# Denominator, |h| and the copies of the turned x2 placed anew on GpSimd, ScalarE and VectorE

## The edit

The iteration table of the routing is spread over more iterations, and route_parts and route_star are each cut into two. ACT copies the turned x2 for groups 0 to 2, ahead of the logits in the same iteration; VectorE still does it for the last group. In the iterations after an attention row ACT takes |h| before g's high half, and POOL the denominator before g's low half. The 1e-9 is added to the row sums by ACT (pair_eps) behind the exponentials, and no more by VectorE. VectorE takes its tail step before it normalizes a pair. In iteration 34 ACT empties y ahead of the reciprocal. The split of the weights takes block 17 ahead of block 16.

```diff
--- before.py
+++ after.py
@@ -44,8 +44,9 @@
 CHUNK = KD * P
 W_CHUNKS = 2 * FB
 SPLIT_FIRST = 14
-SPLIT_ORDER = [*range(SPLIT_FIRST), *range(FB, FB + 5), FB - 2, *range(FB + 5, FB + 9), FB - 1, *range(FB + 9, W_CHUNKS)]
-SPLIT_LATE = {5: FB - 2, 9: FB - 1}
+SPLIT_ORDER = [*range(SPLIT_FIRST), FB + 1, FB, *range(FB + 2, FB + 6), FB - 2, *range(FB + 6, FB + 11), FB - 1,
+               *range(FB + 11, W_CHUNKS)]
+SPLIT_LATE = {6: FB - 2, 11: FB - 1}
 STAGES = 4
 SPARE = 4
 ZW = 192
@@ -72,13 +73,13 @@
 
 TAIL_AT = FB + LAG
 TAIL_END = 13
-TAIL_OF = {18: (0, 0), 20: (0, 1), 22: (0, 2), 24: (0, 4), 26: (0, 6), 30: (0, 9), 33: (0, 11),
+TAIL_OF = {18: (0, 0), 20: (0, 1), 22: (0, 2), 24: (0, 4), 26: (0, 6), 30: (0, 9), 32: (0, 11),
            35: (1, 0), 36: (1, 1), 38: (1, 2), 40: (1, 3), 41: (1, 4), 43: (1, 6), 46: (1, 9), 49: (1, 11)}
 TAIL_OF.update({2 * FB + TAIL_AT + n: (2, n) for n in range(TAIL_END)})
 LATE_OF = {22: (0, 3)}
-NEXT_OF = {24: (0, [4]), 26: (0, [5, 7]), 28: (0, [8]), 30: (0, [9]), 32: (0, [10]),
-           41: (1, [4]), 43: (1, [5]), 44: (1, [7, 8]), 46: (1, [12]), 47: (1, [9, 10])}
-NEXT_OF.update({2 * FB + TAIL_AT + n: (2, [n]) for n in range(TAIL_END)})
+NEXT_OF = {24: (0, [4]), 26: (0, [5, 7]), 28: (0, [8]), 29: (0, [9]), 30: (0, [10, 14]),
+           41: (1, [4]), 42: (1, [5]), 43: (1, [7]), 44: (1, [8]), 45: (1, [12, 13]), 46: (1, [9]), 47: (1, [10]), 48: (1, [14])}
+NEXT_OF.update({2 * FB + TAIL_AT + n: (2, [n, 14] if n == 10 else [n]) for n in range(TAIL_END)})
 OUT_AT = {TAIL_AT + g * FB: g for g in range(ALL - 1)}
 STAR_AT = 3 * FB - 1
 STAR_ROWS_AT = 3 * FB + 2
@@ -372,6 +373,11 @@
             return out_bank(s)[:, 2 * P:2 * P + QT].unsqueeze(1), slice(r, r + 1), new, cols
         return turned[:, 0:2 * QT].rearrange("p (r q) -> p r q", r=2), slice(r, r + 2), new, cols
 
+    def flat(t, u):
+
+        m = steps_of(u)[0] % PROBS
+        return t[0:QT, m:m + 2].rearrange("p m h -> p (m h)")
+
     def sem(name):
         return nc.alloc_semaphore(name)
 
@@ -402,7 +408,6 @@
     exp_ready = sem("exp_ready")
     eps_made = sem("eps_made")
     sum_ready = sem("sum_ready")
-    eps_ready = sem("eps_ready")
     inv_ready = sem("inv_ready")
     p_ready = sem("p_ready")
     invt_ready = sem("invt_ready")
@@ -756,18 +761,16 @@
         for s in range(SPLIT_FIRST):
             weight_high(s)
             weight_low(s)
-        weight_low(FB)
         weight_high(FB + 1)
         weight_low(FB + 1)
+        weight_low(FB)
         pool.wait_ge(coef_ready, 3)
 
         for i in range(NI):
             if 3 <= i <= FB:
                 weight_low(FB + i - 1)
-            if quick(i):
-                g_low(i - 1)
             denominator(i)
-            if i >= 1 and not quick(i):
+            if i >= 1:
                 g_low(i - 1)
             if i in SPLIT_LATE:
                 weight_high(SPLIT_LATE[i])
@@ -1232,6 +1235,13 @@
             nc.scalar.activation(row_eps[0:QT, s % PROBS], row_sum[0:QT, s % PROBS], ACT.Identity,
                                  bias=coef[0:QT, C_EPS:C_EPS + 1]).then_inc(sum_ready, 1)
 
+        def pair_eps(u):
+            s = steps_of(u)[0]
+
+            act.wait_ge(exp_ready, s + 2)
+            nc.scalar.activation(flat(row_eps, u), flat(row_sum, u), ACT.Identity,
+                                 bias=coef[0:QT, C_EPS:C_EPS + 1]).then_inc(sum_ready, 1)
+
         def out_of_psum(s):
             act.wait_ge(pt_psum, s + 1)
             if s >= 2:
@@ -1312,6 +1322,10 @@
         def logits_out(G, n):
             act.wait_ge(lt_psum, G * GTILES + n + 1)
             nc.scalar.copy(lt[:, n * P:(n + 1) * P], tail_bank(G, False)[:, 0:P]).then_inc(lt_ready, 1)
+
+        def x2_turned(G, n):
+            act.wait_ge(x2t_psum, G * GTILES + n + 1)
+            nc.scalar.copy(x2t[:], tail_bank(G, True).rearrange("p (q t) -> p q t", q=KD)).then_inc(x2t_ready, 1)
 
         def route_exponent(G):
             act.wait_ge(dif_ready, G + 1)
@@ -1365,21 +1379,26 @@
                 magnitude(i)
             if i - 1 in LATE_OF:
                 logits_out(LATE_OF[i - 1][0], LATE_OF[i - 1][1] - 1)
+            if i in OUT_AT and i in TURN_OF:
+                x2_out(OUT_AT[i])
             if i >= 1:
                 reciprocal(i - 1)
-            if i in OUT_AT:
+            if i in OUT_AT and i not in TURN_OF:
                 x2_out(OUT_AT[i])
             if i - 1 in SCORE_OF:
                 for s in steps_of(SCORE_OF[i - 1]):
                     exponent(s)
+                pair_eps(SCORE_OF[i - 1])
             if after_row(i):
                 x_high(TURN_OF[i - 1])
+            if i != 1:
+                magnitude(i)
             if quick(i):
                 g_high(i - 1)
-            if i != 1:
-                magnitude(i)
             if i in TAIL_OF:
                 G, n = TAIL_OF[i]
+                if n < GTILES:
+                    x2_turned(G, n)
                 if 1 <= n <= GTILES:
                     logits_out(G, n - 1)
                 elif n == 6:
@@ -1499,14 +1518,8 @@
             tt(prob[0:QT, m, :, 0:n], prob[0:QT, m, :, 0:n],
                row_inv[0:QT, m].unsqueeze(2).broadcast_to([QT, 2, n]), ALU.mult).then_inc(p_ready, 1)
 
-        def flat(t, u):
-            m = steps_of(u)[0] % PROBS
-            return t[0:QT, m:m + 2].rearrange("p m h -> p (m h)")
-
         def pair_inverse(u):
-            dve.wait_ge(exp_ready, steps_of(u)[1] + 1)
-            v.tensor_scalar(flat(row_eps, u), flat(row_sum, u), 1e-9, None, ALU.add).then_inc(eps_ready, 1)
-            dve.wait_ge(eps_ready, u - FIRST)
+            dve.wait_ge(sum_ready, rows_to(steps_of(u)[0]))
             v.reciprocal(flat(row_inv, u), flat(row_eps, u)).then_inc(inv_ready, 1)
 
         def normalize_pair(u):
@@ -1643,6 +1656,8 @@
             link(v.tensor_copy(r_g[1][:], r_rest[:, 0]))
             link(tt(r_rest[:, 1], r_rest[:, 0], r_g[1][:], ALU.subtract))
             link(v.tensor_copy(r_g[2][:], r_rest[:, 1]))
+
+        def route_rows(G):
             for j in range(3):
                 last = tt(rhs_r[:, :, 2 + j], oh_col[:], spread(r_g[j][:], COLS), ALU.mult)
             last.then_inc(rhs_ready, 1)
@@ -1655,6 +1670,7 @@
             link(tt(star[:, 3], W8[0:1, 0], star[:, 2, 0:1].broadcast_to([1, E]), ALU.is_equal))
             link(v.tensor_scalar(table_f[:, 4, 0:1], star[:, 2, 0:1], -1.0, float(E), ALU.mult, ALU.add))
 
+        def route_star_rows(G):
             link(tt(star[:, 0], carry[0:1], star[:, 3], ALU.mult))
             link(v.tensor_reduce(star[:, 1, 0:1], star[:, 0], AX.X, ALU.add))
             link(v.tensor_scalar(star[:, 0, 0:1], star[:, 1, 0:1], float(P), None, ALU.is_ge))
@@ -1714,7 +1730,8 @@
         def tail_out(G, n):
 
             if n < GTILES:
-                x2_turned(G, n)
+                if G == ALL - 1:
+                    x2_turned(G, n)
             elif n == 4:
                 logits_in(G)
             elif n == 6:
@@ -1737,8 +1754,12 @@
                 route_gates(G)
             elif n == 10:
                 route_parts(G)
+            elif n == 14:
+                route_rows(G)
             elif n == 12 and G == GROUPS - 1:
                 route_star(G)
+            elif n == 13:
+                route_star_rows(G)
 
         def rows_out(chunk):
 
@@ -1807,11 +1828,11 @@
                 quotient(i - 1)
             if after_row(i):
                 x_low(TURN_OF[i - 1])
+            if i in TAIL_OF:
+                tail_out(*TAIL_OF[i])
             if i > 1 and i + 1 in TURN_OF:
                 pair_inverse(TURN_OF[i + 1])
                 normalize_pair(TURN_OF[i + 1])
-            if i in TAIL_OF:
-                tail_out(*TAIL_OF[i])
             numerator(i)
             if i == 0:
                 row_inverse(FIRST + 1)
@@ -1854,6 +1875,7 @@
         tail_next(ALL - 1, 8)
         tail_next(ALL - 1, 9)
         tail_next(ALL - 1, 10)
+        tail_next(ALL - 1, 14)
         star_results(1)
         tail_out(ALL - 1, 9)
         route_table(ALL - 1)
```

## What the kernel has to compute

```python
def _attn_ref(q, k, v, n_sink, window):      # q, k, v: 2 x 8 x 768 x 64; 4 sinks, window of 128
    scores = scale * np.matmul(q, k.transpose(0, 1, 3, 2))
    scores = np.where(is_sink | in_window, scores, -1000000000.0)
    scores = scores - np.max(scores, axis=-1, keepdims=True)
    a = np.exp(scores)
    a = a / (np.sum(a, axis=-1, keepdims=True) + 1e-09)
    return np.matmul(a, v)

def _moe_ref(x, w_in, w_out, a, b):          # x: 1536 x 512, w_in: 512 x 2048
    h = x @ w_in
    P = a[0] + a[1] * h + a[2] * h2 + a[3] * h3
    Q = 1.0 + np.abs(b[0]) * np.abs(h) + np.abs(b[1]) * h2
    g = P / (Q + 1e-06)
    return g @ w_out

def _moe2_ref(x, w_gate, w1, w2, capacity):  # 8 experts, capacity 384, w1: 8 x 512 x 1024
    logits = x @ w_gate
    expert_idx = np.argmax(logits, axis=1)
    # gate_w: softmax of the logits at that expert; each expert takes its first 384 tokens
    h = np.maximum(np.einsum('ecd,edf->ecf', disp, w1), 0.0)
    y = np.einsum('ecf,efd->ecd', h, w2)
    # out[i] = gate_w[i] * y[expert_idx[i], pos[i]] for the tokens kept, 0 for the others
```

## Where the time went without the edit

| what | value |
|---|---|
| time, median of 3 runs | 440.05 us (439.38 to 441.07) |
| time of the profiled execution | 440.2 us |
| its span | 438.5 us |
| granted clock of TensorE, mean | 0.997 |
| TensorE matmuls busy | 411.6 us, 94% |
| VectorE busy | 335.2 us, 76% |
| ScalarE busy | 278.2 us, 63% |
| GpSimd busy | 272.2 us, 62% |

### Its profile

One profiled execution on the slowest core, in us unless ns is written; L12 is line 12 of the kernel. 1 busy time (PEld: TensorE's weight loads), 2 busy tenths in 40 slices (PEclk: granted clock), 3 DMA queues, 4 the chain that ended last, 5 costly groups with the idle time before them and its releaser, 6 DMA issues.

```text
span 438.5 us, 8271 instructions
## 1 busy us (share of the span) xinstructions
PE 411.6 (94%) x2690; PEld 345.3 (79%) x2691; DVE 335.2 (76%) x917; ACT 278.2 (63%) x700; POOL 272.2 (62%) x298
## 2 busy tenths in 40 slices
PE   8998898999998999999999999998899999999994
PEld 5666787787887787888877878987778888879973
DVE  3876879878777877889888797778887789863454
ACT  6996875767667666666676677574576576663300
POOL 6998579777775665455545435545569966468301
PEclk9999999999999999999999999999999999999998
DMA  7995233952212212222120320000243300003001
GB/s 224 347 292 167 71 107 77 323 166 75 85 57 85 63 40 59 59 57 59 59 59 1 129 59 13 1 1 0 76 172 91 96 8 18 0 25 120 1 25 51
DMA packets 30076, 37.50 MB, mean 86 GB/s; under 512 B 3536, under 2 KB 21968, under 8 KB 30032
## 3 DMA queue, kind: packets, MB, share of 16 engines
q1 hardware_dynamic: 29552, 35.39, 26.5%
q0 software_dynamic: 480, 1.57, 1.1%
HBM read 29.87 MB, written 7.08 MB: 84 GB/s over the span
## 4 chain that ended last, share of the span: by engine, by line
PE 31%; DVE 22%; POOL 20%; issue 14%; ACT 11%; POOLq 0%; DVEq 0%; ACTq 0%
PE y L845 11%; PE sc_odd L845 10%; POOL g_lo L727 8%; PE sc_even L845 6%; POOL h_den L722 5%; DVE h_num L1553 4%; POOL w_lo L710 4%; DVE h_den L1544 3%; DVE sc_odd L1547 3%; POOL h_den L719 3%; ACT prob L1224 3%; ACT h_inv L1282 2%; ACT sc_odd L1285 2%; DVE h_num L1561 2%; PE turned L845 2%
## 5 line engine op out<-in xcount | busy, mean ns | idle before, releaser
L727 POOL TENSOR_TENSOR g_lo<-h_num,g_hi 128x384 fp32r<-128x384 f32 x64 | 75.8, 1184 | 67.1 <-ACT g_hi L1310 67.0
L845 PE MATMUL sc_odd<-x_hi,w_hi 128*128 128x384 f32 x256 | 89.1, 348 | 6.9 <-DVE h_num L1553 4.8
L845 PE MATMUL sc_odd<-x_hi,w_lo 128*128 128x384 f32 x256 | 86.4, 337 | 0.0
L845 PE MATMUL sc_odd<-x_lo,w_hi 128*128 128x384 f32 x256 | 85.9, 335 | 0.0
L845 PE MATMUL y<-w_hi,g_hi 128*128 128x512 f32 x192 | 79.0, 411 | 2.7 <-POOL g_lo L727 2.2
L719 POOL TENSOR_SCALAR h_den<-h_inv,coef 128x384 f32<-128x384 f32 x64 | 45.0, 703 | 56.0 <-ACT h_inv L1293 53.9
L845 PE MATMUL y<-w_hi,g_lo 128*128 128x512 f32 x192 | 75.6, 394 | 0.0
L845 PE MATMUL y<-w_lo,g_hi 128*128 128x512 f32 x192 | 75.3, 392 | 0.0
L1282 ACT ACTIVATE h_inv<-h_den,coef 128x384 f32<-128x384 f32 x64 | 39.5, 617 | 53.7 <-POOL h_den L722 53.4
L1544 DVE SCALAR_TENSOR_TENSOR h_den<-h_den,coef,sc_odd 128x384 f32<-128x384 f32 x64 | 39.1, 611 | 40.6 <-ACT sc_odd L1285 40.1
L722 POOL TENSOR_TENSOR h_den<-h_den,h_inv 128x384 f32<-128x384 f32 x64 | 66.8, 1043 | 5.3
(11 more groups left out here) (247 smaller groups left out, 792.4 us busy)
## 6 DMA issues: line engine op xcount, KB each, us to landing
qk<-ah SPq DMA_DIRECT2D x40, 178.0 KB, 2.7
stage<-wh SPq DMA_DIRECT2D x26, 256.0 KB, 3.5
vs<-ah SPq DMA_DIRECT2D x48, 128.0 KB, 3.0
sw<-w SPq DMA_DIRECT2D x16, 256.0 KB, 2.7
result<-zeros SPq DMA_DIRECT2D x1, 3072.0 KB, 12.9
x_dram<-x2s SPq DMA_DIRECT2D x12, 256.0 KB, 2.5
spare<-wh SPq DMA_DIRECT2D x6, 256.0 KB, 4.8
qk_spare<-ah SPq DMA_DIRECT2D x8, 178.0 KB, 3.9
```

Source lines behind the costliest of these rows:

```text
L727: nc.gpsimd.tensor_tensor(g_lo[:, s], h_num[:, s], g_hi[:, s], ALU.subtract).then_inc(glo_ready, 1)
L845: return nc.tensor.matmul(dst, lhsT, rhs, start=start, stop=stop)
```

## Timing with the edit

New time over old: 0.9711, so faster.

| what | before | after |
|---|---|---|
| time, median of 4 runs | 439.86 us | 427.22 us (427.02 to 427.87) |
| span of the profiled execution | 438.5 us | 425.3 us |
| TensorE matmuls busy | 411.6 us | 410.9 us |
| span less busy TensorE | 26.9 us | 14.4 us |
| VectorE, ScalarE, GpSimd busy | 335.2, 278.2, 272.2 us | 326.0, 287.6, 272.8 us |

The ratio is 0.9711, with a 95% interval of 0.9689 to 0.9734: 2.9% faster, where 0.7% was forecast. TensorE does the same work in the same busy time; 12.5 us of its idle time are gone. The variant further down with all of the routing put back is given by two of its four executions, since the other two, 435.52 us each, fell in a slower state of the chip.

A forecast was written before the change was run, and what follows sets the result against it. TensorE was taken as nearly the bound; 2.5 us of quotient waits and 1 us of "issue" go, nearly nothing for x2, 0.5 us returns as later g_lo: 3 us net, 437.0 us from 440.05, range 432.5 to 441.5 us.

The forecast's parts named there:

- The mechanism: After an attention row the denominator is ready some 1.5 us sooner, so the quotient frees the hidden bank sooner too.
- the sum: TensorE's waits between 50 and 400 us: savings less what later g_lo gives back, 3 us net, 437.0 from 440.05 us.
- the 4.4 us for the quotient: TensorE's waits for DVE's quotient, 50 to 400 us: perhaps 2.5 of 4.4 us go.
- the 5.3 us put down to "issue": Two TensorE waits, 3.3 and 2.0 us, not known to belong to the same chains: perhaps 1 us goes.
- the 0.8 us for the turned x2: TensorE's waits for the turned x2: nearly nothing of 0.8 us goes, since ACT answers no sooner.
- the later g_lo: POOL's g_lo comes 1.5 to 2 us later, mostly hidden as its reader stands one hidden layer on; 0.5 us may come back.
- The first 50 us stay as they are: The kernel's first 50 us were forecast not to change.
- The other side of the prediction: Delayed numerators and later g_lo, 0.2 us in about twenty row iterations, outweigh 3 us: 443 us; slower by over 0.5%, 0.18.
- the nine numerators: ACT's waits for the turned x2 delay nine numerators, part of the case for 443 us; no separate size given.

## Review

### Why the prediction was right in its mechanism and wrong in its size

The main cause of the 12.6 us is that, in the iterations after an attention row, |h| and the denominator now come before the two halves of g. With these two orders alone the kernel before went from 440.08 to 431.01 us, and with them alone undone the changed kernel went from 427.2 to 435.5 us.

**The mechanism held.** The prediction said that the denominator would be ready some 1.5 us sooner in these iterations, and with it the quotient that frees the hidden bank. Measured from the start of x_hi's copy, the logarithm, which reads the denominator, came 1.23 us sooner in the mean over the first six such iterations (4.33 to 3.10 us).

**The step that failed is the sum.** Between 50 and 400 us it took, of TensorE's waits by name, 2.5 of the 4.4 us for the quotient, 1 of the 5.3 us put down to "issue", nearly nothing of the 0.8 us for the turned x2, and gave 0.5 us back for the later g_lo: 3 us net. The runs showed 10.4 us for the same stretch of time: 3.9 us of the waits for the quotient went, 4.7 us of the "issue" waits, all 0.8 us for x2, and 2.0 us of waits that the sum did not have; g_lo took 1.0 us back. Nothing was wrong with the list of waits, which held 15.3 of the 15.7 us of TensorE's idle time there; the shares of it were too small.
- The largest term that was mis-sized is "issue". Of its 5.3 us the sum took 1 us. The 3.3 us of it before the scores were the same late denominator: the scores wait for ScalarE's copy of the turned probabilities, which stands behind the logarithm in ScalarE's order. They went with the two orders alone. The 2.0 us before the hidden layer had two causes, a late denominator and a bunch of small routing operations on VectorE that held the quotient up by 0.82 us: 1.5 us stayed with the orders alone, 2.1 us with the routing spread and the orders put back, 0.6 us with both.
- The saving was not multiplied by how often it recurs. Six iterations of 1.23 us are 7.4 us, and by the starts of |h| the kernel gained 6.7 us between iterations 2 and 18, where TensorE had been idle for 6.5 us; 4.8 us of this idle time went. From iteration 18 to 33, where TensorE had been idle for 1.7 us in all, the same 1.2 us were saved in each of these iterations and brought 0.5 us at most: with all of the routing put back the lead went from 8.4 us at iteration 18 to 8.9 us at iteration 33, and in the changed kernel, whose spread routing cost 1.2 us there, to 7.7 us. Between iterations 33 and 50 TensorE had been idle for 5.9 us, and again 4.8 us went. The orders alone took 1.9 us of this; the rest came with the spread of the routing, since 3.9 us of idle time stay there with all of the routing put back.
- The waits for the turned x2 were put at nothing, since ScalarE would answer no sooner. They went all the same, but not by that: they are gone with the orders alone and VectorE still making the copies.

**"The first 50 us stay as they are" was wrong.** Iteration 2 began 1.8 us sooner. TensorE's wait there for the turned probabilities fell from 1.8 to 0.4 us and its waits for the row maxima from 1.3 us to none; with the orders alone they stayed at 1.8 and 1.5 us, so the orders did not do this. Block 17's weights go ahead of block 16's, and GpSimd no longer idles 1.78 us for ScalarE's copy. With both orders there, the split of the weights and the epsilon on ScalarE together were worth 2.3 us (431.0 to 428.7 us); which of them brought how much is open.

**The delay of g_lo was right, its cost twice what was said.** It was put at 1.5 to 2 us of delay and 0.5 us of cost. The end of g_lo came 1.66 us later behind x_hi's copy, and TensorE's waits for it rose by 1.0 us, from 2.2 to 3.2 us. The other side of the prediction had 0.2 us in each of some twenty iterations for it, 4 us; there are 19 such iterations (attention is laid into 20, not 24, and the first of them keeps its order), and 1.0 us is what they cost together. The 443 us that it gave also needed a price for the nine numerators, which it did not name.

**The copies of x2 on ScalarE** were feared to delay nine numerators. They did not, nor did they bring a gain: with them back on VectorE the kernel took 427.75 us, with the same span of 425.3 us. All that touches the routing (the tables, the cut of route_star and route_parts, the place of the tail step, and these copies) is worth 1.5 us while the orders stand: with all of it put back the kernel took 428.7 us.

The two orders need each other. GpSimd's alone brought 3.8 us, ScalarE's alone cost 2.1 us, both brought 9.1 us: while GpSimd's next instruction waits for g_hi, putting g_hi behind |h| only makes that wait longer.

### What to carry to other kernels

Where engines that each keep their order pass work round, ask of each one which of its ready instructions the others' chain needs next; put the one that feeds the chain first, and the one whose reader stands far behind second, on all engines of the chain at once. To size such a change, multiply the saving by the number of times it recurs in the stretches where the bounding engine still idles, with that engine's whole idle time there as a second ceiling, and not only the waits that carry the name of the thing. The product is itself a ceiling: it gave 7.4 us where 6.7 us came, 8.3 us where 6.3 us came with the two orders alone, and 4.6 us where 2.6 us came with GpSimd's alone. An "issue" wait can be another engine's lateness, as all five that were traced here were: look in the source for what the instruction waits for, and in the timeline for what ended 0.1 us before it.

### What the runs showed of the hardware

When VectorE normalized a pair beside an operation of GpSimd, one of the two stretched, in most cases GpSimd's. Before the change, at 179.35 us, both began together:

```profile
179.35 2.05 POOL L727 TENSOR_TENSOR g_lo<-h_num,g_hi 128x384 fp32r<-128x384 f32 x1 [3.97 <-ACT g_hi L1310]
...
179.35 1.18 DVE L1519 TENSOR_TENSOR prob<-prob,row_inv 112x976 f32<-112x976 f32 x1
```

g_lo took 2.05 us where its median is 1.02 us; the excess is nearly the 1.18 us of VectorE's operation. At 250.74 us it was VectorE's that stretched, to 2.02 us, beside a g_lo of the usual length that had begun 0.03 us earlier:

```profile
250.74 1.02 POOL L727 TENSOR_TENSOR g_lo<-h_num,g_hi 128x384 fp32r<-128x384 f32 x1 [0.24 <-ACT g_hi L1310]
250.77 2.02 DVE L1519 TENSOR_TENSOR prob<-prob,row_inv 112x976 f32<-112x976 f32 x1
```

The new order does not remove this, it moves it: at 113.72 us of the changed kernel, the denominator's first step took 1.11 us beside a normalization of 0.64 us, where its median is 0.67 us. In the first six iterations with the new orders g_lo went from 1.34 to 1.04 us in the mean and that step from 0.82 to 1.16 us: some 0.3 us of stretching stayed on the way to the logarithm.

The Trainium skill, page "SBUF — State Buffer", section "Who interferes with whom", says that VectorE and GpSimd take one pair of ports by an exclusive lock for a whole instruction, and that a VectorE operation with two inputs in SBUF contends for it with a GpSimd operation that reads SBUF. The trace agrees in the main: the operation that stretched is longer by most of the other's, 1.03 of 1.18 us at 179.35 us, 0.44 of 0.64 us at 113.72 us, 0.84 of 1.02 us at 250.77 us (against the 1.18 us that VectorE's takes at 179.35 us), and in none of the three by the whole of it.
